# Attention with three of a pair's twelve probability tiles turned by DMA in 16-bit halves

**Profiler page.** How to read it: one execution, slowest core, us unless ns; L and a number is a source line. 1 busy time by engine, 2 the same in 40 slices (tenths; PEclk the granted TensorE clock), 3 DMA queues, 4 the chain that set the end, 5 groups by cost and what they waited for, 6 DMA issues and landing times.

```text
span 652.0 us, 10729 instructions
## 1 busy us (share of the span) xinstructions
PE 645.7 (99%) x3962; PEld 574.7 (88%) x3962; DVE 341.4 (52%) x562; ACT 291.5 (45%) x527; POOL 157.7 (24%) x91
## 2 busy tenths in 40 slices
PE   8999999999999999999999999999999999999998
PEld 7767777777677769999999999999999999999997
DVE  6778888787877845432033033132588156551142
ACT  6767677777777744443022013012686045510010
POOL 5573405133166533053000002001324000070000
PEclk8999999999999999999999999999999999999999
DMA  6496565745457401031000000100321000000022
GB/s 221 100 225 167 145 154 115 175 87 157 106 136 148 145 24 49 0 98 65 1 0 1 1 0 1 48 1 24 125 95 65 0 1 1 0 1 1 2 97 98
DMA packets 18127, 46.91 MB, mean 72 GB/s; under 512 B 3152, under 2 KB 7248, under 8 KB 18096
## 3 DMA queue, kind: packets, MB, share of 16 engines
q1 hardware_dynamic: 18096, 46.48, 26.2%
HBM read 24.15 MB, written 3.15 MB: 42 GB/s over the span
## 4 chain that ended last, share of the span: by engine, by line
PE 98%; DVE 1%; ACT 0%; issue 0%; POOL 0%; POOLq 0%
PE ps L462 20%; PE ps L464 20%; PE ps L463 20%; PE ps L519 10%; PE ps L537 10%; PE ps L507 6%; PE ps L508 5%; PE ps L545 1%; PE ps L777 1%; PE ps L695 1%; PE ps L483 1%; PE ps L498 1%; PE ps L471 1%; PE ps L634 0%; PE ps L491 0%; DVE neg_max L1186 0%
## 5 line engine op out<-in xcount | busy, mean ns | idle before, releaser
L885 ACT ACTIVATE prob<-ps,neg_max 128x768 f32<-128x768 f32 x96 | 86.4, 900 | 34.9 <-DVE neg_max L1186 34.8
L1186 DVE TENSOR_REDUCE neg_max<-ps 128x1 f32<-128x768 f32 x96 | 90.4, 949 | 12.6 <-PE ps L508 11.7
L1008 ACT ACTIVATE g_s<-ps 128x384 fp32r<-128x384 f32 x48 | 23.6, 492 | 139.4 <-PE ps L464 139.4
L464 PE MATMUL ps<-u_s,ch_s 128*128 128x384 f32 (+1 forms) x256 | 85.5, 334 | 0.0
L462 PE MATMUL ps<-u_s,ch_s 128*128 128x384 f32 (+1 forms) x256 | 85.5, 334 | 0.0
L463 PE MATMUL ps<-u_s,ch_s 128*128 128x384 f32 (+1 forms) x256 | 85.5, 334 | 0.0
L519 PE MATMUL ps<-ident,prob 128*128 128x128 f32 x576 | 84.0, 275 | 0.2 <-DVE pt L1196 0.2
L519 PEld LDWEIGHTS ps<-ident,prob 128*128 128x128 f32 x576 | 67.9, 141 | 15.7 <-ACT prob L885 6.0
L507 PE MATMUL ps<-ka,qa 128*128 128x384 f32 x192 | 73.7, 384 | 0.5 <-ACT prob L885 0.2
L1324 DVE TENSOR_TENSOR act_u<-ps,act_u 128x384 f32<-128x384 f32 (+1 forms) x32 | 16.9, 555 | 99.8 <-PE ps L464 99.8
L538 PE MATMUL ps<-pt,v_s 128*64 128x384 f32 x192 | 68.8, 494 | 0.0
(11 more groups left out here) (162 smaller groups left out, 1302.1 us busy)
## 6 DMA issues: line engine op xcount, KB each, us to landing
stage<-ch_dram SPq DMA_DIRECT2D x9, 768.0 KB, 4.5
qa<-pair_s SPq DMA_DIRECT2D x30, 192.0 KB, 3.0
ka<-pair_s SPq DMA_DIRECT2D x30, 192.0 KB, 4.0
raw<-q_dram SPq DMA_DIRECT2D x8, 384.0 KB, 3.2
raw<-k_dram SPq DMA_DIRECT2D x8, 384.0 KB, 4.7
v_s<-v_dram SPq DMA_DIRECT2D x16, 192.0 KB, 2.4
out_dram<-act_u SPq DMA_DIRECT2D x16, 192.0 KB, 1.9
qb<-pair_s SPq DMA_DIRECT2D x15, 192.0 KB, 3.4
```

The costliest lines, as they stand in the source:

```text
L464: return pe.matmul(o, a_hi, b_hi, start=False, stop=stop)
L885: act.activation(prob[:, s % 2, :].rearrange("p (c k) -> p c k", c=2), ps[:, 2 * (s % 2):2 * (s % 2) + 2, 0:HS], ACT.Exp, bias=neg_max[:, ...
L1186: dve.tensor_reduce(neg_max[:, s % 12:s % 12 + 1], ps[:, slot:slot + 2, 0:HS], AX.XY, ALU.max, negate=True).then_inc(s_max, 1)
```

**Old kernel.**

| | us |
|---|---|
| median of three executions | 655.33 |
| the profiled execution | 654.07 |
| its span in the profile | 652.0 |
| TensorE busy (PE) | 645.7 (99%) |
| VectorE busy (DVE) | 341.4 (52%) |
| ScalarE busy (ACT) | 291.5 (45%) |
| GpSimd busy (POOL) | 157.7 (24%) |

**Reference program.**

```python
# q, k, v: (2, 8, 768, 64); centroids: (8, 16, 64)
q_assign = np.argmax(np.einsum('bhsd,hcd->bhsc', q_n, c_n), axis=-1)
k_assign = np.argmax(np.einsum('bhsd,hcd->bhsc', k_n, c_n), axis=-1)
mask = q_assign[:, :, :, None] == k_assign[:, :, None, :]
scores = scale * np.matmul(q, k.transpose(0, 1, 3, 2))
scores = np.where(mask, scores, -1000000000.0)
scores = scores - np.max(scores, axis=-1, keepdims=True)
attn = np.exp(scores)
attn = attn / (np.sum(attn, axis=-1, keepdims=True) + 1e-09)
out = np.matmul(attn, v)
```

**Modification.** Tiles 0, 6 and 9 of each pair are no longer turned on TensorE. ScalarE writes them to a buffer of their own (`prob_x`). GpSimd copies the 32-bit tile into two planes of 16-bit halves, one DMA from SyncE transposes both planes, and GpSimd copies the halves back into `pt` as 32-bit numbers. The order of the steps in a pair is changed on TensorE, ScalarE, VectorE and GpSimd; `prob` has a third buffer, and the loops over pairs on SyncE and GpSimd are written out.

```diff
+TURNED = (0, 6, 9)
+ON_PE = tuple(s for s in range(12) if s not in TURNED)
+def pe_tiles(p, s):
+    return len(ON_PE) * (p + s // 12) + sum(x < s % 12 for x in ON_PE)
+def turned_tiles(p, s):
+    return len(TURNED) * (p + s // 12) + sum(x < s % 12 for x in TURNED)
+def prob_slot(s):
+    return ON_PE.index(s % 12) % 3
...
+                prob2 = sb(a1, "prob2", [P, S], F32)
+                prob_x = sb(a1, "prob_x", [P, S], F32)
+                halves = sb(a1, "halves", [P, 2, S], U16)
+                halves_t = sb(a1, "halves_t", [P, 2 * NT, P], U16)
...
 # SyncE
+            def turn_tile(p, s, first=False):
+                n = turned_tiles(p, s)
+                sp.wait_ge(s_halves, n + 1)
+                if not first:
+                    sp.wait_ge(s_pt_x, n)
+                sp.dma_start_transpose(halves_t[:], halves[:].rearrange("p h n -> p (h n)")).then_inc(s_halves_t, 16)
             def pair(p, first=False, last=False):
+                turn_tile(p, 0, first=first)
                 if not first:
                     sp.wait_ge(s_pv, 4 * p)
                     load_v(p, 1)
                 sp.wait_ge(s_score, 12 * p + 6)
                 stack(p + 1, 0)
+                turn_tile(p, 6)
                 sp.wait_ge(s_pv, 4 * p + 2)
                 load_v(p + 1, 0)
                 oh_in(p + 1, 0)
                 if not last:
                     sp.wait_ge(s_sims, p + 3)
                     load_qk(p + 2)
+                turn_tile(p, 9)
...
 # GpSimd
+            def split_tile(p, s, first=False):
+                n = turned_tiles(p, s)
+                pool.wait_ge(s_exp, 12 * p + s + 1)
+                if not first:
+                    pool.wait_ge(s_halves_t, 16 * n)
+                pool.tensor_copy(halves[:], prob_x[:].bitcast(U16).rearrange("p (n h) -> p h n", h=2)
+                                 ).then_inc(s_halves, 1)
+            def join_tile(p, s, first=False):
+                half, t = s // HT % 2, s % HT
+                pool.wait_ge(s_halves_t, 16 * (turned_tiles(p, s) + 1))
+                if not (first and s < NT):
+                    pool.wait_ge(s_pv, 4 * p + s // HT - 1)
+                pool.tensor_copy(pt[:, half, :, t * P:(t + 1) * P].bitcast(U16).rearrange("p k (q h) -> p h k q", h=2),
+                                 halves_t[:].rearrange("p (h k) q -> p h k q", h=2)).then_inc(s_pt_x, 1)
 # in its pair(p): high parts of q and k and one low part as before, then
+                join_tile(p, 0, first=first)
+                if not last:
+                    pool.tensor_tensor(pair_s[:, 1, 1, :], raw[:, 1, :], pair_s[:, 1, 0, :],
+                                       ALU.subtract).then_inc(s_qk_split, 1)
+                split_tile(p, 6)
+                for n in weights:
+                    weights_hi(n)
+                join_tile(p, 6)
+                split_tile(p, 9)
+                for n in weights:
+                    weights_lo(pool, n)
+                join_tile(p, 9)
+                if not last:
+                    split_tile(p, 12)
                 if scaled:
                     scale_q(p + 2)
                     centroids_of(p + 2)
...
 # TensorE, pair(p), in its new order (p > 0, not last)
+                next_score(p, 2)
+                weighted_v(p - 1, 1, 1)
+                next_score(p, 3)
+                transposed(p, 0, 1); transposed(p, 1, 1)
+                next_score(p, 4)
+                transposed(p, 0, 2); transposed(p, 1, 2)
+                sims(p + 1)
+                next_score(p, 5)
+                transposed(p, 0, 3)
+                sims_transpose(p + 1)
+                transposed(p, 1, 3)
+                o_transpose(p - 1, 1)
+                next_score(p, 6)
+                weighted_v(p, 0, 0)
+                next_score(p, 7)
+                transposed(p, 0, 4); transposed(p, 1, 4)
+                next_score(p, 8)
+                transposed(p, 0, 5); transposed(p, 1, 5)
+                oh_transpose()
+                next_score(p, 9)
+                weighted_v(p, 0, 1)
+                next_score(p, 10)
+                transposed(p, 0, 7); transposed(p, 1, 7)
+                next_score(p, 11)
+                transposed(p, 0, 8); transposed(p, 1, 8)
+                next_score(p, 12)
+                weighted_v(p, 1, 0)
+                next_score(p, 13)
+                transposed(p, 0, 10); transposed(p, 1, 10)
+                o_transpose(p, 0)
+                transposed(p, 0, 11); transposed(p, 1, 11)
...
 # weighted_v
+                if after - 3 in TURNED:
+                    pe.wait_ge(s_pt_x, turned_tiles(p, after))
...
 # ScalarE: exp of a turned tile
+                    if not (first and s == 0):
+                        act.wait_ge(s_halves, turned_tiles(p, s))
+                    to = prob_x[:]
...
-    nc = bacc.Bacc("TRN2", target_bir_lowering=False, num_devices=1)
+    nc = bacc.Bacc("TRN2", target_bir_lowering=False, num_devices=1, dynamic_dma_scratch_size=2048)
```

More of the change, by code:

```diff
@@ L18 @@
 BF16 = mybir.dt.bfloat16
+U16 = mybir.dt.uint16
 ALU = mybir.AluOpType
@@ L267, in clustered_mixer, with prob_of @@
         XT_BANK = (2, 3, 4, 5, 6, 7)
+        def prob_of(s):
+            slot = prob_slot(s)
+            return prob2[:] if slot == 2 else prob[:, slot, :]
         DEN = [s // HT % 2 * NT + s % HT * 2 + s // NT for s in range(12)]
@@ L329, in _ @@
             pair(0, first=True)
+            for p in range(1, NP - 2):
+                pair(p)
             load_weights(W_CH1[0])
             load_weights(W_CH1[1])
-            with sp.Fori(1, NP - 2) as p:
-                pair(p)
             pair(NP - 2, last=True)
+            turn_tile(NP - 1, 0)
             sp.wait_ge(s_pv, 4 * NP - 4)
             load_v(NP - 1, 1)
+            turn_tile(NP - 1, 6)
+            turn_tile(NP - 1, 9)
             load_weights(W_CH1[2])
@@ L407, in pair @@
             def pair(p, first=False, scaled=True, last=False, weights=()):
                 if not last:
[L410 to L414, removed]
+                    if not first:
+                        pool.wait_ge(s_stack[0], 96 * p)
+                    pool.wait_ge(s_stack[1], 96 * p + 96)
+                    rounded(pair_s[:, 1, 0, :], raw[:, 1, :], [P, S]).then_inc(s_qk_split, 1)
@@ L425, in _ @@
             centroids_of(1, first=True)
-            pair(0, first=True, weights=W_TOK2)
-            with pool.Fori(1, NP - 2) as p:
+            split_tile(0, 0, first=True)
+            pair(0, first=True, weights=W_TOK1)
+            pair(1, weights=W_TOK2)
+            for p in range(2, NP - 2):
                 pair(p)
-            pair(NP - 2, scaled=False, weights=W_CH1[0:2])
-            pair(NP - 1, scaled=False, last=True, weights=W_CH1[2:3])
+            pair(NP - 2, scaled=False, weights=W_CH1[0:1])
+            pair(NP - 1, scaled=False, last=True, weights=W_CH1[1:2])
             pool.wait_ge(s_stack[0], 96 * NP - 96)
@@ L441, in _ @@
             pool.wait_ge(s_x, 2 * NP)
-            split_weights(W_CH1[3])
+            for n in W_CH1[2:4]:
+                split_weights(n)
             pool.wait_ge(s_u_pe, 2 * DT * B)
@@ L526, in weighted_v @@
                 pe.wait_ge(s_v[j], 16 * p + 16)
-                pe.wait_ge(s_pt[0], 3 * n + 3)
-                pe.wait_ge(s_pt[1], 3 * n + 3)
+                after = 3 * (2 * j + half) + 3
+                pe.wait_ge(s_pt[0], pe_tiles(p, after))
+                pe.wait_ge(s_pt[1], pe_tiles(p, after))
+                if after - 3 in TURNED:
+                    pe.wait_ge(s_pt_x, turned_tiles(p, after))
                 if j == 0 and half == 0:
@@ L879, in exp @@
             def exp(p, s, first=False):
[L880 to L885, removed]
+                act.wait_ge(s_max, 12 * p + s + 1)
+                n = ON_PE.index(s % 12) if s % 12 in ON_PE else -1
+                if n >= 0:
+                    if not (first and n < 3):
+                        act.wait_ge(s_pt_pe[0], pe_tiles(p, s) - 2)
+                        act.wait_ge(s_pt_pe[1], pe_tiles(p, s) - 2)
+                    to = prob_of(s)
+                else:
+                    if not (first and s == 0):
+                        act.wait_ge(s_halves, turned_tiles(p, s))
+                    to = prob_x[:]
+                act.activation(to.rearrange("p (c k) -> p c k", c=2),
                                ps[:, 2 * (s % 2):2 * (s % 2) + 2, 0:HS], ACT.Exp, bias=neg_max[:, s % 12:s % 12 + 1],
@@ L890, in evict @@
                 half, t = s // HT % 2, s % HT
-                act.wait_ge(s_pt_pe[0], 12 * p + s + 1)
-                if t == 0 and not (first and s < NT):
+                act.wait_ge(s_pt_pe[0], pe_tiles(p, s) + 1)
+                if s % HT <= 1 and not (first and s < NT):
                     act.wait_ge(s_pv, 4 * p + s // HT - 1)
@@ L914, in pair @@
                 n = 4 * p
-                if first:
-                    exp(p, 1, first)
-                evict(p, 0, first)
+                exp(p, 1, first)
```

(58 more changed lines are left out.)

104 lines of the change are left out of this document (38 added, 66 removed).

**Outcome.** The edit cost 6.3% of the run time.

The changed kernel took 697.46 us (median of four executions, 693.83 to 698.09) against 655.36 us before: 1.0626 times as long, 95% interval 1.0593 to 1.0658, or 42.1 us more. The profiled execution took 697.82 us, its span is 696.0 us.

What follows compares the result with a forecast made beforehand. The prediction took TensorE to bound attention: 655.3 us less 15.8 for 24 tiles off it gave 639.5, and about 6 us given back in attention plus 0.5 at its end made 646 us, range 637 to 674.

Steps and rivals of the forecast that it cites:

- if nothing else became late: Whole kernel: 24 tiles off TensorE with no new waits, 655.3 - 15.8 = 639.5 us.
- busy in all 26.00 us: Attention window: TensorE bounds the kernel, busy throughout, while VectorE is busy for about 21 us and GpSimd about 8.
- The gain per tile: TensorE in attention: six transposes, 0.66 us a tile; 24 tiles save 15.8 us, all on the path setting the end.
- the pair at about 25 us: Attention loop: a pair lasts about 25 us, and TensorE wants tile 9 after about 15.7 us.
- The pieces of the turning chain: Tiles 6 and 9 in sequence: row maximum and exp 1.9 us, four copies 6.4, two DMAs 8 to 10.
- The turning DMA: Between GpSimd's split and join: no row for it, put at 4 to 5 us from loads and busy engines.
- 6.5 us of lost time: Given back: about 6 us in attention from TensorE's waits in each pair, plus 0.5 us at attention's end.
- the deadline of tile 9: Each pair: tile 9 ready after 16.3 to 18.3 us, wanted after about 15.7; TensorE waits 0.6 to 2.6 us.
- The way to the other side: Turning DMA takes 6 us with queueing, TensorE waits 4.6 us per pair: 676 us; slower by over 0.2% had 0.39.

**Why the prediction was wrong.**

The change moves three of a pair's twelve probability tiles from TensorE to a chain of GpSimd, DMA and GpSimd, and draws anew the order in which the engines work through a pair. I predicted 646 us (637 to 674); it took 697.5 us instead of 655.4.

**The main cause is the new order of the lists, which the prediction took as free.** Its sum began with "if nothing else became late", 639.5 us, and had no term for the order. With the changed kernel's lists and hand-overs, but splits, turns and joins cut to a few elements, the kernel took 680.1 us: 40.6 us above that sum, of the 51.5 us by which the forecast missed. With all tiles on TensorE and nothing turned, the new order took 690.0 us and the old order, with the same buffers and loops, 656.3 us: 33.7 us. New in the first half of a pair alone it took 665.4 us, in the second half alone 681.9 us. One place was seen in the trace: while TensorE does a product with the values, VectorE stands idle for 1.2 us; then it has row maximum, eviction, head sum, two steps of the one-hot rows (which mark each token's nearest centroid) and the next row maximum in a row, and TensorE waits 1.0 us for the one-hot rows in each of seven pairs. Only moving these two steps to VectorE's idle time gave 7.1 us back with all tiles on TensorE, and 6.1 us in the changed kernel itself.

**The order's price depends on what it is combined with.** It is 33.7 us with all tiles on TensorE and 10.1 us with three tiles off and the turning cut to a few elements (680.1 against 670.0 us). With the full turning, the turn of tile 6 at the same place in both, the new order is the faster one by 23.5 us (699.8 against 723.4 us). So the turning in the old order would have lost more, and "order" and "tiles off TensorE" can't be priced apart for certain: only their sum in the changed kernel, 33.7 - 9.9 = 23.8 us, doesn't depend on which is taken first.

**The step that failed first was reading "busy in all 26.00 us" as a bound by TensorE's work alone.** The same work in another order took 32.8 us a pair instead of 28.0. That TensorE was full before because every other list handed its pieces over just in time is my reading; what the traces show is the other side of it. After the change the same window shows TensorE at 22.95 us, with fewer pieces on VectorE and ScalarE too, and waits for VectorE's copies of 8.2 us in all where there had been 0.2 us.

**The gain per tile was mis-sized.** The price of a tile's transposes, 0.66 us in the chain, was read rightly and is still 0.67 us in the trace after. But taking 24 tiles off TensorE in the new order gave 9.9 us (690.0 to 680.1 us) and not 15.8. In the old order, with even the join of tile 0 moved out of the way, it gave 0.7 us in most pairs instead of 2.0 (27.3 against 28.0 us), and the whole kernel stood at 661.0 us. Part of this is that the transposes were also what TensorE did while row maximum and exponentials of the next tile were under way: it waited for exponentials there, where with all tiles it never did. More of the seen waiting was for the short joins, which still went through a DMA. A chain of back-to-back work on one engine gave an upper bound of what its removal brought, not the gain. The prediction also put the pair at about 25 us, with no row for it; a pair had lasted 28.0 us, and by the prediction's own 0.66 us a tile 26.0 would have been left.

**The pieces of the turning chain were sized well, their sum and their place were not.** Split and join were put at 1.6 us each and took 1.47 and 1.92 us. The turning DMA was put at 4 to 5 us and landed after 3.8 us at the median, 7.1 us at most. The prediction gave all this 6.5 us of lost time, 6 us of it spread over the pairs as waits for tile 9 and 0.5 us at the end of the attention. It was 17.3 us: with the DMA alone cut to one block of 128x128 the kernel took 686.4 us, with the copies cut too 680.1 us, so 11.1 us for the full DMA and 6.2 us for the full copies. And it was the other way round in place. Against the kernel with all of it cut, five inner pairs lost 2.6 us together, the last pairs 11.2 us and the first ones 3.1 us. There TensorE waited up to 4.7 us at a time for a join, and its granted clock fell to the lower of its two levels, for 20.4 us in all against 3.4 us in the kernel before; how much of the time lost there is the clock and how much the wait isn't separated. The prediction also counted only the deadline of tile 9 and not the place of each turn in SyncE's list. A turn stands there behind other transfers or in front of them: behind, it is late (with tile 9 alone turned in the old order, 7.7 us from split to landing); in front, the others are (with tile 6 alone turned, TensorE waited 14.7 us for transfers of the one-hot rows).

**The way to the other side named the direction and the wrong cause.** It gave 676 us, just outside the stated range, for a turning DMA of 6 us. The account by the runs, each term a difference of two kernels: 655.4, + 0.9 for the frame (buffers, written-out loops, places of the weights), + 33.7 for the order, - 9.9 for the tiles off TensorE, + 6.2 for the copies, + 11.1 for the DMA = 697.4 us.

**What stays open.** The transposes of tiles 0, 6 and 9 were put into the new order at places of my choice, so some of the 33.7 us may be that choice; moving them wasn't tried. The kernel with nothing turned in the new order, which has no such places, has pairs of 30.8 us against 28.0 before, so it can't be all. And I know one place at which the order loses time, the one-hot steps, not the rest.

**What to carry to other kernels.**

When a diff both takes work off the fullest engine and reorders the lists, cost the order as a change of its own: put the new order on paper with the durations of the rows, look where the second engine has nothing to do and then several pieces in a row, and build it alone before believing the gain. Build it with the change in place too: an order that costs 33.7 us alone saved 23.5 us where the turning was real. Look at the first and the last rounds of a loop apart from the inner ones, and at the granted clock there. Full time on one engine is a bound only if the others can hand over their pieces sooner than they do. A step that is put into an in-order DMA queue has two prices, the one that it waits for and the one that those behind it wait.

**What the runs showed of the hardware that I had not expected.**

A tiny VectorE instruction can take as long as the GpSimd instruction beside it. The addition of 1e-9 to 128x6 sums took 1175 ns on average with its result in SBUF, 159 ns with its result in PSUM. In the changed kernel 15 of the 16 run beside a GpSimd instruction and take 0.28 to 3.14 us; 14 of them end 0.02 to 0.03 us after it (the 15th stands beside two that the view shows as one). The one with no GpSimd instruction beside it takes 0.16 us. Going back to PSUM made the changed kernel 4.4 us faster at the median, of which an unknown part is the clock. In the timeline:

```profile
118.48 1.47 POOL L415 TENSOR_TENSOR raw<-raw,scale 128x768 f32<-128x768 f32 x1
118.67 1.30 DVE L1262 TENSOR_SCALAR rden<-den 128x6 f32<-128x6 f32 x1
```

The Trainium skill, GPSIMD Engine Reference, section "Key points", says that GpSimd shares its SBUF interfaces with VectorE and contends with VectorE instructions in a 2-port mode or with two SBUF inputs; the two rows agree with such a hold-up, and which mode the instruction ran in no run here shows.

A turn of 384 KB in 16-bit halves from SBUF to SBUF landed in 3.8 us, about as an ordinary load of that size, but held SyncE's list for 1.49 us at the median and up to 2.82 us, where a plain transfer holds it for 0.3 to 1.0 us. Its price lies also in the list, for what stands behind it.
